# Where a fused attention and mixture-of-experts kernel makes its tile-table constants and splits the last chunks of a weight set

**Profile.** How to read it: one execution, slowest core, us unless ns; L and a number is a source line. 1 busy time by engine, 2 the same in 40 slices (tenths; PEclk the granted TensorE clock), 3 DMA queues, 4 the chain that set the end, 5 groups by cost and what they waited for, 6 DMA issues and landing times.

```text
span 1284.6 us, 21248 instructions
## 1 busy us (share of the span) xinstructions
PE 1190.4 (93%) x6591; PEld 1042.2 (81%) x6592; DVE 502.8 (39%) x1069; ACT 450.4 (35%) x821; POOL 475.4 (37%) x477
## 2 busy tenths in 40 slices
PE   5999999999999999999996299999999999999970
PEld 5999999889999999998985278888888888888860
DVE  6666666553444443444475421111111111111134
ACT  4555565433434353434431022222222222222210
POOL 6545555480010100101389659099980000001305
PEclk8999999989999999999997599999999999999995
DMA  6554554410010000101232714274511111112518
GB/s 171 147 160 143 146 169 134 134 43 1 1 50 1 18 31 0 49 0 49 81 134 95 261 56 157 84 254 177 180 41 41 41 41 49 41 41 73 155 41 294
DMA packets 80360, 121.49 MB, mean 95 GB/s; under 512 B 29312, under 2 KB 29312, under 8 KB 80320
## 3 DMA queue, kind: packets, MB, share of 16 engines
q1 hardware_dynamic: 59216, 74.05, 18.3%
q10 hardware_dynamic: 15264, 27.79, 6.3%
q0 software_dynamic: 5840, 19.14, 4.4%
HBM read 86.35 MB, written 34.60 MB: 94 GB/s over the span
## 4 chain that ended last, share of the span: by engine, by line
PE 90%; DMA 3%; DVE 2%; POOL 1%; SPq 1%; issue 1%; ACT 1%; ACTq 0%; DVEq 0%; POOLq 0%
PE ps L1018 7%; PE ps L1193 6%; PE ps L1195 6%; PE ps L1194 6%; PE ps L1169 6%; PE ps L1171 6%; PE ps L1170 6%; PE ps L1076 5%; PE ps L1078 5%; PE ps L1077 5%; PE ps L1092 5%; PE ps L1093 5%; PE ps L1091 5%; PE ps L982 3%; PE ps L1179 3%; PE ps L983 2%
## 5 line engine op out<-in xcount | busy, mean ns | idle before, releaser
L434 POOL TENSOR_TENSOR W<-raw,W 128x512 fp32r<-128x512 f32 x160 | 207.9, 1299 | 13.3
L920 DVE TENSOR_TENSOR hT_lo<-ps,hT_hi 128x512 fp32r<-128x512 f32 x82 | 52.8, 686 | 309.0 <-ACT hT_hi L630 309.0
L453 POOL DMA_INDIRECT x_sorted<-x,rows_of x36 | 36.3, 1008 | 291.9 <-DVE rows_of L817 280.3
L432 POOL TENSOR_SCALAR W<-raw 128x512 fp32r<-128x512 f32 x160 | 101.7, 635 | 106.7 <-DMA raw<-w_all 105.3
L1169 PE MATMUL ps<-W,xs_hi 128*128 x328 | 132.9, 405 | 3.3 <-DVE xs_lo L914 3.3
L1076 PE MATMUL ps<-x_hi,W 128*128 128x384 f32 x384 | 132.8, 346 | 2.0 <-DVE g_sb L759 2.0
L1193 PE MATMUL ps<-W,hT_hi 128*128 x328 | 130.3, 397 | 2.3 <-DVE hT_lo L920 2.3
L759 DVE SCALAR_TENSOR_TENSOR g_sb<-ps,h_abs 128x384 f32<-128x384 f32 x96 | 53.5, 557 | 200.2 <-ACT h_abs L572 198.1
L1195 PE MATMUL ps<-W,hT_lo 128*128 x328 | 130.3, 397 | 0.0
L1194 PE MATMUL ps<-W,hT_hi 128*128 x328 | 130.3, 397 | 0.0
L1078 PE MATMUL ps<-x_hi,W 128*128 128x384 f32 x384 | 130.2, 339 | 0.0
(11 more groups left out here) (167 smaller groups left out, 2304.2 us busy)
## 6 DMA issues: line engine op xcount, KB each, us to landing
raw<-w_all SPq DMA_DIRECT2D x80, 512.0 KB, 6.6
xs<-x_sorted ACTq DMA_DIRECT2D x43, 256.0 KB, 2.6
y_packed<-y_sb ACTq DMA_DIRECT2D x41, 256.0 KB, 2.0
q_raw<-qT SPq DMA_DIRECT2D x64, 144.0 KB, 3.0
k_raw<-kT SPq DMA_DIRECT2D x64, 144.0 KB, 3.0
y_packed<-x2T SPq DMA_DIRECT2D x14, 512.0 KB, 3.7
out<-y_high ACTq DMA_DIRECT2D x18, 256.0 KB, 5.0
v_sb<-v SPq DMA_DIRECT2D x32, 128.0 KB, 2.2
```

The source lines that it names most:

```text
L434: pool.tensor_tensor(W[:, buf, 1, at], raw[buf][c // 2][:, c % 2, :], hi.bitcast(FP32), ALU.subtract).then_inc(s_w, 1)
```

**Old kernel.**

- time, median of 3 runs: 1287.86 us (1284.44 to 1288.12)
- the profiled execution: time, span: 1286.34 us, 1284.6 us
- busy share of PE, PEld, DVE, ACT, POOL: 93%, 81%, 39%, 35%, 37%
- mean granted clock of TensorE: 0.962
- chain that ended last, by engine: PE 90%, DMA 3%, DVE 2%, POOL 1%

**Computes.**

```python
# attention: batch 4, 8 heads, 576 positions, 64 per head, mask in blocks of 64
attn = softmax(where(mask, q @ k.T / sqrt(64), -1e9)) @ v
x = attn as [2304, 512]
# dense layer, 512 -> 2048 -> 512, softplus between
h = x @ w_in
x = (maximum(h, 0) + log1p(exp(-abs(h)))) @ w_out
# experts: 8 of them, 512 -> 1024 -> 512, relu between
noisy = x @ w_gate + log1p(exp(x @ w_noise)) * noise
top2 = the two largest of noisy, in each row; top2_w = softmax over these two
for e in range(8):
    for k in range(2):
        rows = top2[:, k] == e
        out[rows] += top2_w[rows, k] * (maximum(x[rows] @ w1[e], 0) @ w2[e])
```

**Modification.** DVE's eleven instructions that make constants from `iota_e` (multiples of 8, the expert offsets, a triangle of comparisons) move from behind the six dense groups to the front of them. POOL's scatter of the last group moves ahead of the splits of set 3's last four chunks. No instruction is added or taken away.

```diff
--- before
+++ after
@@ POOL @@
                     split_chunk(3, c - 4)
                 if c == 9:
                     scatter(GROUPS - 2)
+            scatter(GROUPS - 1)
             for c in range(CPW - 4, CPW):
                 split_chunk(3, c)
-            scatter(GROUPS - 1)
             for n in range(4, SETS):
                 for c in range(CPW):
                     split_chunk(n, c)
@@ DVE @@
             dve.wait_ge(s_const, 11)
-            group(0, False)
-            with dve.Fori(1, GROUPS) as g:
-                group(g, True)
-
             n = [0]
 
             def step(ins):
...
             step(dve.tensor_scalar(shift, iota_e[:, :], float(CAP), None, ALU.mult))
             step(dve.tensor_tensor(t_tri[:, :, :], iota_e[:, :, None].to_broadcast([P, NE, NE]),
                                    iota_e[:, None, :].to_broadcast([P, NE, NE]), ALU.is_ge))
+
+            group(0, False)
+            with dve.Fori(1, GROUPS) as g:
+                group(g, True)
 
             for j in range(GT):
                 take_x2T(GROUPS - 1, j)
```

**Effect.** The edit hardly moved the run time (-0.36%).

| | before | after |
|---|---|---|
| time, median of 9 runs each | 1286.70 us | 1282.02 us |
| range of the runs | 1284.44 to 1288.28 us | 1278.67 to 1286.92 us |
| profiled execution: time, span | 1286.34, 1284.6 us | 1278.67, 1276.9 us |
| mean granted clock | 0.962 | 0.967 |

The ratio is 0.9964, with a 95% interval of 0.9947 to 0.9981: the changed kernel is 4.7 us faster. In a later round of runs the same kernel had 0.9961 (0.9942 to 0.9980), 1280.19 against 1285.44 us.

What follows compares the result with a forecast made beforehand. The prediction took the unhidden chain from dense layer to experts (DVE, PE, POOL's scatters, first tile's load) as the bound: 3.9 + 1.2 + 0.8 - 0.4 = 5.5 us saved, giving 1282.4 us, range 1278.5 to 1286.5 us.

Steps and rivals of the forecast that it cites:

- main term: Behind the dense layer: with DVE's constants gone, the copy of the first transposed tile starts at about 688.95, saving 3.9 us.
- The clock term: Routing on PE: first routing matmuls and second transposes run before the granted clock falls, together saving 1.2 us.
- The contention term: Routing chain on DVE: it no longer works beside POOL's splits, saving an estimated 0.8 us.
- The term for the front: Ahead of the first dense group: constants taking 7.7 us in DVE's 7.24 us of idle time may lose about 0.4 us.
- alone this would stop at POOL: Before the last scatters: without the reorder, earlier routing stops at POOL, whose last split ended 0.97 us before the first scatter.
- The way to a slower kernel: Front constants take much longer beside POOL, deferred splits delay the next expert's weights: some 3 us lost, 1291 us; slower: 0.03.

**Why the prediction was right, and where a step was wrong.**

**The sum and its main term held.** The prediction was 5.5 us, from four terms; the kernel gained 4.7 us (1286.70 to 1282.02, ratio 0.9964, interval 0.9947 to 0.9981). From the last dense matmul to the first expert matmul the trace shortened by 5.86 us. **The main cause is that DVE's eleven small constant instructions no longer stand between the last dense group and its routing**: the copy of the first transposed tile started 5.64 us behind the last dense matmul before and 1.77 us after, 3.87 us sooner, against 3.9 forecast. With POOL's new order alone, and the constants left where they were, the copy kept its 5.65 us, POOL waited 9.59 us for the rows, and no gain can be told from zero (ratio 0.9995, 0.9981 to 1.0010). With the constants moved alone, the kernel gained in both rounds of runs (0.9963 and 0.9981).

**The clock term held: 1.28 us against 1.2.** The routing's first matmuls were forecast to run ahead of the clock's fall, and did, 1.06 us in place of 1.89. That it is the clock was shown apart: with POOL's order alone and added matmuls in PE's idle gap, the stretch from the first copy to the first routing multiply fell from 10.36 to 7.66 us, with the constants still in the way. The size is partly luck, since the moment of the fall moves: a second trace of the changed kernel has 1.28 us again, but two others with the constants in front have 2.0 and 2.3.

**The contention term held: 0.71 us against 0.8.** From the first routing multiply to the first scatter it took 5.38 us beside POOL's splits and 4.67 without most of them. With POOL's order alone it took 4.35, and the multiply itself 0.18 in place of 0.58. It depends on how many splits still run beside it: in a second trace of the changed kernel the term is 1.03 us, and 0.12 in that of the kernel with twice the zero rows. The Trainium skill, "SBUF — State Buffer", section "SBUF: two separate sides", says that VectorE and GpSimd take a shared pair of ports by an exclusive lock; these rows agree with that, but do not show the lock itself.

**The term for the front was mostly too large.** The constants were forecast to cost 0.4 us ahead of the first dense group, as 7.7 us of work in 7.24 of idle time. In this trace they took 6.6 us and ended 0.65 us before DVE's next input, and from the first dense matmul to the first `down` it was 8.95 us after and 8.82 before, 0.1 us more. In two of the five traces with the constants in front, those of the constants alone and of twice the zero rows, they took the 7.7 us and left no idle time, and that stretch was 9.40 and 8.98 us.

**What failed is the step "alone this would stop at POOL".** It says that the constants' move by itself would win only the 0.97 us that POOL had waited. Measured, the constants alone gained 4.8 us in one round of runs (0.9963, interval 2.4 to 6.9 us) and 2.4 in another (0.9981, interval 0.3 to 4.6 us, which the 0.97 lies in). The gate, POOL's splits ahead of the scatters, was read rightly: counted from the first dense matmul, the first scatter moved by 0.1 us to later in one trace and by 0.9 to earlier in the other.

What the step left out is what follows the gate. Eight stores of zero rows behind the experts' lists, 2.1 MB, start as soon as DVE has counted the rows. Where they go out together with the scatters' 1.57 MB, the last scatter lands 5.7 us after its start; in the first of the two traces they had a start of 3.4 us while POOL was still splitting, and it landed in 2.70, so that the first expert matmul came 2.9 us sooner though the gate had not moved. With the zero rows doubled in the changed kernel the time rose by 5.9 us, which shows that bytes end this stage. In the second trace the zero rows met the scatters after all (5.62 us), and the first expert matmul came 1.06 us sooner, about what the step says.

So POOL's order opens the gate, but can put the scatters back among the zero rows: between one pair of traces it brought the first scatter 5.67 us forward and the first expert matmul 2.64, between the other 3.40 and 3.55. By the earlier ratios it added nothing to the constants (0.9964 with both, 0.9963 with the constants alone), in the later round 3.0 us. How often either happens stays open, as does the part of the 4.8 us that the trace with 2.9 does not show; that both parts together gain about 5 us does not hang on it.

**The way to a slower kernel did not come about.** The deferred splits fitted ahead of the next set's load, with 1.20 us of POOL's waiting left, and the experts took no longer (552.9 us from their first matmul to the end of the span, 553.3 before). The constants in front cost 0.1 us in this trace and 0.6 in the worst of five.

**What to carry to other kernels.**

Between two dense stages, where one engine's small instructions stand in a chain that nothing hides, look for those that need nothing from the stage before, and put them where that engine idles anyway: here 7.24 us of idle time took up the work, which ran for 6.6 us in three traces and 7.7 in two, at a cost of 0.6 us at most. When an engine is named as a second gate, follow the chain past it as well: what goes out while the gate is shut (here the zero rows) can be taken off the stretch behind it, so opening the gate may return less than its width. Compare traces from an event of the stage in question, since spans of single executions differ by more than such a change is worth; and where two engines reach the stage by ways of their own, as PE and POOL do here, from an event ahead of both as well. What is left in this stage is for a later kernel: the first tile's load took 6.64 us in the kernel before, beside the next set's weights, where the median of such loads is 2.6; nothing here tests whether it could go ahead of them.

**What the runs showed of the hardware that was not expected.**

**Light work does not hold the clock.** Windows of one microsecond (window, length, busy time and count of each engine, granted clock, DMA share, GB/s), of the kernel after:

```profile
689.10:690.10 1.00, 0.68 (x6) 0.45 (x5) 0.28 (x1) 0.00 (x0) 0.92 (x2) 1.00 0.00 0
690.10:691.10 1.00, 0.53 (x3) 0.53 (x3) 0.41 (x1) 0.00 (x0) 1.00 (x2) 0.69 0.00 0
691.10:692.10 1.00, 1.00 (x7) 1.00 (x7) 0.00 (x0) 0.00 (x0) 0.92 (x2) 0.50 0.00 0
```

and of the kernel before:

```profile
690.60:691.60 1.00, 0.00 (x0) 0.00 (x0) 0.93 (x3) 0.00 (x0) 0.92 (x2) 1.00 0.00 0
691.60:692.60 1.00, 0.00 (x0) 0.00 (x0) 0.97 (x2) 0.00 (x0) 1.00 (x2) 0.57 0.00 0
```

The clock falls from 2.4 to 1.2 GHz in a window 4.4 to 5.4 us behind the last dense matmul in both, though after the change PE transposes and routes in between, and before it stood idle. Such work puts the fall off by little, and not always: in five traces with it the second tile's routing matmuls started 4.8 us behind the last dense matmul and took 1.89 us in three of them, but 1.14 and 1.06 in the other two, and the third tile's took 1.89 in all five. The routing gained because it moved ahead of the fall. With 18 fp32 matmuls of 128 columns run back to back in the gap the routing matmuls that started 8.7 us behind the last dense matmul still took 1.06 us, their time at the full clock. The Trainium skill, "TensorE: Matmul & The Clock Gate", part 1, says that activity releases the throttle; the trace agrees, and adds that this routing did not keep it released.

**The dense layer has two lengths.** The changed kernel ran from its first `down` matmul to the last dense matmul in 418.63 us in one profile and in 420.30 in another. The window 660 to 672 us, in the last group, in which PE waits once for DVE, whose routing runs beside POOL's splits (2.20 us in the first trace, 1.89 in the second), of the first:

```profile
660.00:672.00 12.00, 9.80 (x49) 8.53 (x49) 8.39 (x15) 3.66 (x8) 8.19 (x10) 1.00 0.49 175
```

and of the second:

```profile
660.00:672.00 12.00, 10.12 (x44) 8.98 (x43) 8.21 (x18) 3.08 (x6) 8.18 (x10) 0.86 0.48 175
```

The clock falls there in some executions and not in others: of the eight profiles four have 0.86 in this window and four 1.00, over kernels with either order. The four with 0.86 took 420.3 to 420.7 us for the dense layer, the other four 418.3 to 418.6. The longer wait goes with the full clock here, so its length alone does not decide it, and nothing in this study tells what does.
